# Reordering the first attention units and splitting one spatial turn in a fused attention and two-MLP kernel

## The edit

On TensorE, the scores of unit 2 stand ahead of the transposes of tile 1, which move behind unit 0. On ScalarE, the exponentials of unit 0 stand ahead of the two copies that set the second half of tile 0, and the copy of tile 1's queries moves into the pass of unit 0. On GpSimd, heads 4 to 7 of the bias come from heads 0 and 1 in two instructions, each with a signal of its own, and no longer from heads 0 to 3 in one. For the first spatial block turned inside the mix (that of tile 1, in the pass of tile 0), VectorE turns one half where both were, and the other behind the low part of the gated transposes (gT_lo, L1176); ScalarE's copies of it are parted likewise.

```diff
--- before.py
+++ after.py
@@ -575,10 +575,11 @@
             pool.iota(col[:, :], pattern=[[1, S]], base=0, channel_multiplier=0,
                       allow_small_or_imprecise_dtypes=True).then_inc(s["iota_ready"], 1)
             load_chunk(0)
-            pool.wait_ge(s["bias_all"], 1)
-            pool.tensor_scalar(bias[:, NP:H, :].rearrange("p h c -> p (h c)"),
-                               bias[:, 0:NP, :].rearrange("p h c -> p (h c)"), 2.0 ** -NP, None,
-                               ALU.mult).then_inc(s["bias_late"], 1)
+            pool.wait_ge(s["bias_set"], 1)
+            for done in (4, 6):
+                pool.tensor_scalar(bias[:, done:done + 2, :].rearrange("p h c -> p (h c)"),
+                                   bias[:, 0:2, :].rearrange("p h c -> p (h c)"), 2.0 ** -done, None,
+                                   ALU.mult).then_inc(s["bias_late"], 1)
             pool.wait_ge(s["chunk_loaded0"], 16)
             load_chunk(1)
             for n in range(ready["out"]):
@@ -809,7 +810,7 @@
             def every():
                 set_half(1, 0)
                 set_half(1, 1)
-                act.wait_ge(s["bias_late"], 1)
+                act.wait_ge(s["bias_late"], 2)
                 all_patches()
                 for tile in (1, 2):
                     set_first(tile, 0, q_d_turned[:, :, tile * P:(tile + 1) * P])
@@ -836,12 +837,11 @@
                         mix_hi(0, True)
 
             def window():
+                exps(0)
                 set_half(1, 0)
                 set_half(1, 1)
-                exps(0)
                 exps(1)
                 normal_half(0)
-                set_first(1, 0, q_turned[:, 1, :, :])
                 all_patches()
                 for k in range(ALONE):
                     t, q = (k - LAG) // NP, (k - LAG) % NP
@@ -851,6 +851,8 @@
                     normal_half(k + 1)
                     if k in (19, 23):
                         wsp_hi(0, 0, (k - 19) // NP, False)
+                    if k == 0:
+                        set_first(1, 0, q_turned[:, 1, :, :])
                     if k == NP:
                         x_hi(0)
                         set_first(2, 0, q_turned[:, 0, :, :])
@@ -875,11 +877,13 @@
                     normal_half(a + 2)
                     probs_out(a + 1)
                     if t + 1 < NT:
-                        for h in range(2):
+                        for h in range(2 if t else 1):
                             wsp_hi(0, t + 1, h, False)
                     exps(a + 4)
                     if a + 3 <= LAST:
                         normal_half(a + 3)
+                    if t == 0:
+                        wsp_hi(0, 1, 1, False)
                     if a + 2 <= LAST:
                         probs_out(a + 2)
                 x_hi(TILES - 1)
@@ -1028,7 +1032,7 @@
                 tile, p = k // NP, k % NP
                 i, w = tile % NT, width(tile % NT)
                 if tile == 0 and p:
-                    dve.wait_ge(s["bias_late" if p > 1 else "bias_all"], 1)
+                    dve.wait_ge(s["bias_late" if p > 1 else "bias_all"], max(p - 1, 1))
                 if p == 0 and tile and i < 3:
                     if tile == 1:
                         dve.wait_ge(s["bias_all"], 3)
@@ -1136,7 +1140,7 @@
                     gv_lo(b, t - 1)
                 normed(b, t)
 
-            def turn_wsp(b, t):
+            def turn_wsp(b, t, hs=(0, 1)):
 
                 if b == 0:
                     dve.wait_ge(s["rows_loaded"], 16 * TURNS * (t + 1))
@@ -1150,7 +1154,7 @@
                         dve.wait_ge(s["mixed"], NT + max(t - 1, 0))
                     elif t > 1:
                         dve.wait_ge(s["mixed"], NT + t - 1)
-                for h in range(2):
+                for h in hs:
                     half = slice(h * HALF, (h + 1) * HALF)
                     dve.transpose(turned_wsp(b, t)[:, half, :].rearrange("p k (r a) -> p a k r", a=TURNS),
                                   wsp_blocks(t if b else 0)[:, :, half, :]).then_inc(s["wsp_turned"], 1)
@@ -1241,7 +1245,7 @@
                 dve.wait_ge(s["iota_ready"], 7)
                 dve.wait_ge(s["bsp_loaded"], 16)
                 dve.wait_ge(s["bias_all"], 3)
-                dve.wait_ge(s["bias_late"], 1)
+                dve.wait_ge(s["bias_late"], 2)
                 for b in range(B):
                     wait(dve, "h_ps", b * NT)
                     apart(dve)
@@ -1333,9 +1337,11 @@
                     turn_next(a)
                     gate(0, t, False)
                     if t + 1 < NT:
-                        turn_wsp(0, t + 1)
+                        turn_wsp(0, t + 1, (0, 1) if t else (0,))
                     unit(a + 1, True)
                     gT_lo(0, t)
+                    if t == 0:
+                        turn_wsp(0, 1, (1,))
                     turn_next(a + 1)
                     if a + 2 <= LAST:
                         unit(a + 2, True)
@@ -1662,12 +1668,12 @@
                 score(1)
                 turn_half(1, 0)
                 turn_half(1, 1)
-                pe.wait_ge(s["first_set"], 2)
-                turn_first(1, 0)
-                turn_first(1, 1)
                 score(2)
                 for k in range(ALONE):
                     unit(k, 0 if k == LAG - 1 else k - LAG if k > LAG else None)
+                    if k == 0:
+                        turn_first(1, 0)
+                        turn_first(1, 1)
                     if k in (2, 3):
                         turn_first(2, 3 - k)
                 wait(pe, "v_relu", NT)
```

## What the kernel has to compute

```python
# attention: B, H, S, D = 2, 8, 768, 64; n_global, n_local = 8, 96
scores = q @ k.T / sqrt(D) + bias          # bias: -slope[h] * distance, slope[h] = 2 ** -(h + 1)
scores = where(is_global | is_local, scores, -1e9)
a = exp(scores - max(scores)); a = a / (sum(a) + 1e-9)
x = (a @ v), heads side by side            # B x 768 x 512
# first MLP, with a spatial gate
h = relu(x @ w_in); u, v = h[..., :512], h[..., 512:]
v_n = (v - mean(v)) / sqrt(var(v) + 1e-6)
v_s = w_spatial @ v_n + b_spatial          # mixes the 768 rows
x = (u * v_s) @ w_out
# second MLP, with a low-rank mix of rows
u = x + (U @ V mix of the rows of x)       # rank 32
return u + relu(u @ w_ch1) @ w_ch2         # 512 -> 2048 -> 512
```

## The kernel as it stood

| | |
|---|---|
| median of 3 runs | 534.66 us (534.27 to 535.04) |
| profiled execution | 532.91 us, span 531.1 us |
| TensorE (PE) busy | 517.8 us, 97% of the span |
| VectorE (DVE) busy | 277.7 us, 52% |
| ScalarE (ACT) busy | 188.0 us, 35% |
| GpSimd (POOL) busy | 136.0 us, 26% |
| granted TensorE clock | 9 tenths or more in each of 40 slices |
| chain that ended last | PE 85%, DVE 7%, issue 3%, ACT 2% |

### Its profile

The page is one execution under the profiler, slowest core; times in us unless marked ns, Lnnn a source line. Parts: engine busy times, 40 slices in busy tenths (PEclk is TensorE's granted clock), DMA queues, the critical chain, the costliest instruction groups (busy, mean ns, idle before and its releaser), DMA issues.

```text
span 531.1 us, 7582 instructions
## 1 busy us (share of the span) xinstructions
PE 517.8 (97%) x2654; PEld 406.9 (77%) x2654; DVE 277.7 (52%) x767; ACT 188.0 (35%) x470; POOL 136.0 (26%) x165
## 2 busy tenths in 40 slices
PE   6899999999999999999999999999999999999996
PEld 4666666677777788888888888888888888888885
DVE  4878898787776458765422564341256522111112
ACT  4777786766666433331420101021010121001010
POOL 6853604122222011381599920000000000000000
PEclk9999999999999999999999999999999999999999
DMA  7887756635743033292133300020000002000002
GB/s 150 196 208 153 144 108 140 138 77 110 135 70 107 12 51 52 34 177 68 39 120 118 120 1 2 0 80 0 0 1 0 1 0 81 0 1 0 1 0 84
DMA packets 72186, 36.89 MB, mean 69 GB/s; under 512 B 57424, under 2 KB 66896, under 8 KB 72144
## 3 DMA queue, kind: packets, MB, share of 16 engines
q1 hardware_dynamic: 51024, 20.10, 18.3%
q0 software_dynamic: 4512, 14.29, 9.5%
q10 hardware_dynamic: 16608, 1.97, 2.8%
HBM read 32.15 MB, written 3.15 MB: 66 GB/s over the span
## 4 chain that ended last, share of the span: by engine, by line
PE 85%; DVE 7%; issue 3%; ACT 2%; DMA 1%; SPq 1%; DVEq 0%; ACTq 0%
PE ps L1458 73%; PE ps L1423 4%; PE ps L1479 3%; PE ps L1507 3%; DVE sc L1041 1%; PE ps L1596 1%; DMA qk_first<-in_q 1%; ACT pr L694 1%; DVE q_turned L983 1%; DVE pr L1056 1%; PE ps L1606 1%; DVE wsp_turned L1155 1%; DVE xT_lo L1014 0%; DVE small L1113 0%; ACT pT L708 0%
## 5 line engine op out<-in xcount | busy, mean ns | idle before, releaser
L1367 DVE SCALAR_TENSOR_TENSOR hT_lo<-ps,hT_hi 128x512 fp32r<-128x512 f32 x48 | 33.2, 692 | 167.5 <-ACT hT_hi L900 167.5
L900 ACT ACTIVATE hT_hi<-ps 128x512 fp32r<-128x512 f32 x48 | 28.7, 598 | 223.2 <-PE ps L1458 223.2
L694 ACT ACTIVATE pr<-sc,small 128x256 f32<-128x256 f32 (+1 forms) x96 | 46.2, 483 | 32.3 <-DVE small L1041 31.4
L1041 DVE CUSTOM_DVE_ANT_0 sc<-ps,bias 128x256 f32<-128x256 f32 (+1 forms) x96 | 35.0, 400 | 12.0 <-PE ps L1479 10.4
L1458 PE MATMUL ps<-win_hi,xT_hi 128*128 128x512 f32 x96 | 39.9, 416 | 0.3 <-issue 0.3
L1210 DVE STREAM_TRANSPOSE ys<-tokens 32x128 f32<-32x128 f32 x128 | 38.6, 302 | 1.8
L1458 PE MATMUL ps<-win_hi,xT_lo 128*128 128x512 f32 x96 | 37.7, 393 | 0.0
L1458 PE MATMUL ps<-win_lo,xT_hi 128*128 128x512 f32 x96 | 37.5, 391 | 0.0
L1458 PE MATMUL ps<-uT_hi,w1a_hi 128*128 128x512 f32 x96 | 37.4, 390 | 0.0
L1458 PE MATMUL ps<-uT_hi,w1a_lo 128*128 128x512 f32 x96 | 37.4, 389 | 0.0
L1458 PE MATMUL ps<-uT_lo,w1a_hi 128*128 128x512 f32 x96 | 37.4, 389 | 0.0
(11 more groups left out here) (161 smaller groups left out, 1112.9 us busy)
## 6 DMA issues: line engine op xcount, KB each, us to landing
w_raw<-in_moe_w_ch POOLq DMA_DIRECT2D x16, 512.0 KB, 4.1
vn<-in_v SPq DMA_DIRECT2D x12, 256.0 KB, 3.3
out<-ys SPq DMA_DIRECT2D x11, 256.0 KB, 2.3
wsp<-in_moe_w_spatial POOLq DMA_DIRECT2D x28, 96.0 KB, 3.5
qk_late<-in_q SPq DMA_DIRECT2D x24, 112.0 KB, 3.6
qk_late<-in_k SPq DMA_DIRECT2D x24, 112.0 KB, 3.6
vp<-in_v SPq DMA_DIRECT2D x10, 224.0 KB, 4.0
w_raw<-in_moe_w_in POOLq DMA_DIRECT2D x4, 512.0 KB, 5.1
```

The lines of the kernel that those rows point to most:

```text
L694: act.activation(pr[:, k % 3, e, 0:w], sc[:, k % 2, e, 0:w], ACT.Exp, bias=nmax[:, k % 2, e:e + 1], scale=-1.0, accum_out=sums[:, k % 3, e ...
L900: act.activation(hT[0][:, n % 2, :], h1_ps(n), ACT.Relu).then_inc(s["hT_hi"], 1)
L1041: dve.tensor_tensor_reduce(out=sc[:, k % 2, e, 0:w], in0=scores_ps(k, e)[:, 0:w], in1=bias[:, 2 * p + e, WINDOW - w:WINDOW], scale=-SCALE, ...
L1367: dve.scalar_tensor_tensor(hT[1][:, n % 2, :], h1_ps(n), 0.0, hT[0][:, n % 2, :], ALU.max, ALU.subtract).then_inc(s["hT_lo"], 1)
```

## A guess before measuring

TensorE, busy for 97% of the span, was taken to bound nearly all of it. Gains of 0.65 us at the start and 0.45 us in the spatial pass, 1.1 us off 534.66, gave 533.5 us, range 532.5 to 534.6.

## On the chip

New time over old: 0.9954, so close to no change.

| | before | after |
|---|---|---|
| median | 534.48 us (533.89 to 535.04, 5 runs) | 531.65 us (531.50 to 531.90, 5 runs) |
| profiled execution | 532.91 us, span 531.1 us | 531.50 us, span 529.6 us |
| VectorE's scores step (L1041, now L1045), idle before it | 12.0 us | 10.5 us |

The kernel is faster: the ratio of the times is 0.9954 (0.9941 to 0.9968), that is 2.5 us of 534.5 (1.7 to 3.2), and 2.8 us between the medians. The forecast was 533.5 us with a range from 532.5. The two profiled spans differ by only 1.5 us, and that gap between the spans and the times is half of this study.

What follows compares the result with a forecast made beforehand.

Steps and rivals of the forecast that it cites:

- both places: Where TensorE has slack: the first 25 us, where three engines hand units over, and the single wait inside the first spatial pass.
- the scores of unit 2 would start near 10.8 us: Start, TensorE: these scores wait only for the copies of tile 0's second half, so start 2.2 us sooner than 13.05.
- VectorE would keep less than TensorE gains: Start: TensorE gains 0.9 us; VectorE's copy of tile 1's keys follows the transposes, so its scores move 0.6 to 0.7 us.
- the shift would reach the end: After the start: TensorE is close to full and split w_in pieces are ready well before use, so the gain lasts.
- Splitting the spatial turn: First spatial pass: a half turn of 0.79 us leaves the path to gT_lo; about 0.45 of 0.48 us idle comes back.
- the size of the start: First 25 us: the gain kept from the new order there, counted as 0.65 us in the forecast.
- The transposes of tile 1: Start, TensorE: eight transposes behind unit 0, placed at 13.5 to 14.8 us, cost about 1.3 us without their waits.
- a mere permission for unit 2: Start: the bias, ready at 10.90 us before, has its first half ready about 2 us sooner, permitting the earlier scores.
- The sum: Whole kernel: 0.65 us at the start plus 0.45 us in the spatial pass, 1.1 us taken off 534.66 us.

## Afterwards

### Why the prediction had the direction and less than half of the size

**The main cause.** The kernel got 2.8 us faster (534.48 to 531.65 us) because TensorE makes the scores of the third unit of attention (unit 2, counted from 0; a unit is one tile of 128 rows and a pair of heads) before it waits for tile 1's queries and keys, and no longer behind them. With that order alone put back, and all else as changed, the kernel took 533.67 us beside 533.95 for the kernel before: the times show nothing of the gain. With that order alone brought into the kernel before, it took 532.60 beside 533.74 us, 1.1 us less. The bias, the exponentials and the parted turn show a gain only on top of it: without them, one at a time, the changed kernel took 0.7, 0.5 and 0.4 us more.

**What held.** The forecast had the direction and both places. It said that the scores of unit 2 would start near 10.8 us and not at 13.05; they start at 10.27. It said that VectorE would keep less than TensorE gains, since its copy of tile 1's keys has to follow the transposes of tile 1. And it said that the shift would reach the end: of the 1.03 us by which the first product with w_in comes sooner (25.17 against 26.20 us) nothing is given back. (534.66 - 1.1 is 533.56 us; the forecast wrote 533.5.)

**The turn held.** Splitting the spatial turn was put at 0.45 us. The traces give 9.39 - 9.02 = 0.37 us from the scores of unit 32 to the first product with wout, and with the turn in one part again the changed kernel took 532.06 us, 0.4 more, though its runs (531.78 to 532.88) overlap those of the changed kernel.

**The step that failed is the size of the start, put at 0.65 us.** The forecast reached it by letting VectorE's copy of tile 1's keys start near 15.0 us and the scores steps of units 3 and 4 move with it by 0.6 to 0.7 us. The copy came at 15.32 us and not 15.72, the first step of unit 3 moved by 0.38 us, that of unit 4 by 1.15, and the first product with w_in by 1.03. Three things differ from the forecast.

1. *The transposes of tile 1 cost more.* They were put at about 1.3 us behind unit 0. From their start at 13.31 us to the next product it is 1.76 us. That is why the copy and unit 3 gained less than forecast.

2. *VectorE's steps beside GpSimd's.* The forecast took the bias in two instructions as a mere permission for unit 2. But it also lets GpSimd end the bias at 10.55 us and not 10.90, and split w_in as much sooner. VectorE's copy of the global keys (128x64 elements) can fall under one of these subtractions: with the bias whole in the changed kernel it took 0.57 us in place of 0.20, unit 4's first step came at 18.17 us and not 17.82, and the kernel took 532.39 us. The other 0.77 us of unit 4's 1.15 lie in three steps of VectorE between the first steps of units 3 and 4: the sum of the exponentials, the scaling and two bias copies took 0.36, 0.52 and 0.88 us before, and 0.15, 0.29 and 0.56 after. The bias doesn't make that, for with the bias whole they took 0.15, 0.29 and 0.56 too, with GpSimd where it stood in the kernel before. Nor does it need the new order: the kernel before with three idle products in the wait has the same short steps. Unit 3's first step lies at 16.42 us in the kernel before and at 16.38 and 16.33 in those two, so a few hundredths may decide it; what held the first of the steps was not found. The forecast had no such term, and it is in part luck that 0.65 us lies as near as it does to the 1.03 of the traces: one part came out smaller than forecast, and another was not in it.

3. *The profiled execution of the kernel before wasn't a typical one.* It took 532.91 us, while the three timed runs given with it lay from 534.27 to 535.04. The sum was worked out on the trace of that execution and taken off the median of the longer ones. The changed kernel's profiled execution, 531.50 us, stands within 0.4 us of all its runs. The difference between the two gaps, (534.48 - 532.91) - (531.65 - 531.50) = 1.4 us, is the part of the gain that the comparison of the two traces can't show, and without it the time would have been in the range. Over 60 timed runs of the kernel before the spans go from 531.2 to 533.2 us, with a median of 532.0; that trace has 531.1.

**What the longer executions of the old order do.** A profiled execution of the kernel before with only the turn parted, which has the old start and a span of 532.6 us, had TensorE at its lower rate until about 20.6 us and not until about 15.4: the same scores took 1.23 us before that point and 0.70 after it, and the first product with w_in came at 27.93 us, 1.73 later than in the faster trace. Two tests part this from the wait for the landing of tile 1's queries and keys. With the loads reordered so that they land sooner, the old order took 532.35 us against 533.74, but its spans spread over 2.9 us, and a profiled execution had the rate low until 19.2 us: so the late rise comes without the wait too. With three idle products in the wait it took 533.33 against 533.96 us, and its spans spread over 1.5 us and not 1.9.

An early rise buys little. With the turn in one part again the changed kernel rose about 2 us sooner, and VectorE's copy of tile 1's keys started 0.60 us sooner, but the copy of the global keys behind it then took 0.75 us beside a subtraction of GpSimd's, and unit 3's first step came at 16.00 us against 16.04.

**What stays open.** Each of the six profiled executions of the new order (the changed kernel, four with one part taken out, and the kernel before with the order alone) reached the higher rate between about 13.5 and 17.5 us, and their first products with w_in lie within 0.6 us (25.09 to 25.70). Why the new order never showed the late rise is not settled. I thought it was because TensorE is busy without a break from 10.3 us on; but without the idle products of the first two units the changed kernel took 531.87 us and its spans spread over 0.6 us only, and the old order with the landing gone was busy from 9.95 us on and rose late all the same. That this rise makes the whole scatter is argued from five traces with the old order on TensorE; only one execution of each kernel has a trace. So how the 1.4 us that the two traces don't show come about is argued and not shown. Without the early exponentials the kernel took 532.17 us, 0.5 more, and its first product with w_in came 0.53 us later; which step makes that was not followed.

### What to carry to other kernels

Ahead of an instruction that waits for a load, put all work of the same engine that doesn't need it; by itself that took 1.1 us off this kernel. Before a difference is worked out on a trace, compare the profiled execution's own time with the timed runs: where it lies 1.6 us below their median, that much of the change may happen where the trace doesn't show it. An edit that moves one engine's work by 0.3 us can lengthen or shorten another engine's instructions beside it, so its price is more than the waits it removes. And before shorter instructions are put down to an edit, look for them in a run without it: here the same short steps stood in a run without the parted bias and in one without the new order.

### What the runs showed of the hardware that was not expected

The end of TensorE's lower rate, read from durations (1.22 against 0.71 us for the same four records of idle products), came at about 15.4, 20.6 and 19.2 us in executions of the old order, the last after 9 us of work without a break, and the granted clock read 1.00 in the windows looked at. A copy of 128x64 elements on VectorE took 0.20 us where it began 0.15 us before the end of a subtraction of GpSimd's, and 0.57 to 0.75 us where it began 0.5 to 0.7 us before that end; each time it ended within 0.05 us behind the subtraction. It took 0.43 us beside GpSimd's issue of a load (16.61 us, with the old order put back), and ended with it.
